# Low halves of the first network's gate and of six token blocks: another engine, and another order at the change of networks

**Profiler page.** The page is one execution under the profiler, slowest core; times in us unless marked ns, Lnnn a source line. Parts: engine busy times, 40 slices in busy tenths (PEclk is TensorE's granted clock), DMA queues, the critical chain, the costliest instruction groups (busy, mean ns, idle before and its releaser), DMA issues.

```text
span 895.9 us, 14212 instructions
## 1 busy us (share of the span) xinstructions
PE 876.3 (98%) x4560; PEld 735.1 (82%) x4560; DVE 606.6 (68%) x1122; ACT 410.2 (46%) x753; POOL 230.9 (26%) x285
## 2 busy tenths in 40 slices
PE   6999989999999999989999999999999999999998
PEld 3666668888888788877999999999999999999997
DVE  4666659988877898997656556565655566565555
ACT  5788856444775354854432332333134224313410
POOL 3855524222332423421201220220122022112100
PEclk9999999999999999999999999999999999999999
DMA  6133326000384000450414431541343145133303
GB/s 239 56 109 108 112 51 141 0 1 1 80 190 107 0 0 0 111 112 1 99 31 95 111 59 52 111 111 27 85 111 66 46 111 111 35 76 64 64 0 141
DMA packets 22981, 67.78 MB, mean 76 GB/s; under 512 B 4128, under 2 KB 4640, under 8 KB 22944
## 3 DMA queue, kind: packets, MB, share of 16 engines
q0 software_dynamic: 8896, 29.36, 18.1%
q1 hardware_dynamic: 13904, 37.58, 12.7%
q10 hardware_dynamic: 144, 0.39, 0.1%
HBM read 34.83 MB, written 3.15 MB: 42 GB/s over the span
## 4 chain that ended last, share of the span: by engine, by line
PE 89%; DVE 6%; issue 2%; ACT 2%; POOL 1%; DMA 0%; DVEq 0%; ACTq 0%
PE banks L821 29%; PE banks L749 25%; PE banks L579 12%; PE banks L720 12%; PE banks L625 4%; PE banks L606 4%; PE banks L666 3%; PE banks L636 1%; DVE pool L1321 1%; DVE x_lo L1376 1%; PE banks L677 1%; DVE pool L1331 1%; DVE pool L1324 1%; DVE pool L1344 1%; DMA prm<-params 0%
## 5 line engine op out<-in xcount | busy, mean ns | idle before, releaser
L1470 DVE SCALAR_TENSOR_TENSOR pool<-banks,p_norm,pool 128x512 f32<-128x512 f32 x180 | 133.5, 748 | 66.7 <-PE banks L821 64.9
L821 PE MATMUL banks<-w_hi,g_hi 128*128 128x512 f32 x384 | 149.4, 389 | 1.4 <-ACT pool L1082 1.4
L821 PE MATMUL banks<-w_hi,g_lo 128*128 128x512 f32 x384 | 150.6, 392 | 0.0
L821 PE MATMUL banks<-w_lo,g_hi 128*128 128x512 f32 x384 | 150.5, 392 | 0.0
L448 POOL TENSOR_TENSOR g_lo<-pool,g_hi 128x512 fp32r<-128x512 f32 x48 | 64.3, 1339 | 165.8 <-ACT g_hi L978 165.8
L517 POOL DMA_DIRECT2D w_lo<-w_sum x15 | 13.2, 877 | 317.7 <-ACT w_lo L999 317.5
L749 PE MATMUL banks<-x_hi,w_hi 128*128 128x384 f32 x256 | 86.1, 336 | 3.0 <-DVE x_lo L1376 3.0
L749 PE MATMUL banks<-x_hi,w_lo 128*128 128x384 f32 x256 | 86.0, 336 | 0.0
L749 PE MATMUL banks<-x_lo,w_hi 128*128 128x384 f32 x256 | 85.7, 335 | 0.0
L821 PEld LDWEIGHTS banks<-w_hi,g_hi 128*128 128x128 f32 x384 | 72.1, 188 | 15.5 <-issue 1.8
L821 PEld LDWEIGHTS banks<-w_hi,g_lo 128*128 128x128 f32 x384 | 72.0, 187 | 15.1
(11 more groups left out here) (129 smaller groups left out, 1860.9 us busy)
## 6 DMA issues: line engine op xcount, KB each, us to landing
w_raw<-weights SPq DMA_DIRECT2D x48, 512.0 KB, 4.3
w_lo<-w_raw POOLq DMA_DIRECT2D x44, 512.0 KB, 5.4
w_lo<-w_sum POOLq DMA_DIRECT2D x15, 384.0 KB, 4.0
pool<-kT SPq DMA_DIRECT2D x8, 400.0 KB, 4.7
pool<-v SPq DMA_DIRECT2D x8, 384.0 KB, 3.0
out<-pool SPq DMA_DIRECT2D x12, 256.0 KB, 2.0
pool<-qT SPq DMA_DIRECT2D x7, 384.0 KB, 4.0
pool<-qT ACTq DMA_DIRECT2D x1, 384.0 KB, 4.8
```

Of the source, the lines that this page charges most:

```text
L821: mm = pe.matmul(banks[:, bank, :], g[:, s, f * SUP + at:f * SUP + at + P], w_cols(w, p2 * SLOT + DOWN_AT[f], DM), start=(f == 0 and n == ...
L1470: dve.scalar_tensor_tensor(out=to, in0=d_bank, scalar=share, in1=to, op0=ALU.mult, op1=ALU.add)\
```

**Timings so far.**

| | before |
|---|---|
| median time | 897.06 us |
| profiled execution: its time, its span | 897.72 us, 895.9 us |
| TensorE busy | 876.3 us, 98% |
| VectorE busy | 606.6 us, 68% |
| ScalarE busy | 410.2 us, 46% |
| GpSimd busy | 230.9 us, 26% |
| start of the first network: second exp of step 0 ends; TensorE stands still | 124.8 us; 129.0 to 131.6 us |
| low half of the gate of step 1 done; down product of step 1 starts | 136.7 us; 139.0 us |
| one step of the first network on TensorE | 5.44 us (2.72 up, 2.72 down) |
| GpSimd low half of the gate, 48 of them | 1.34 us each |
| change of networks: TensorE stands still | 381.5 to 383.9 us |
| ScalarE copy, and VectorE subtraction, of 128x768 | 0.83 us; 0.95 us |

**Reference program.**

```python
scores = q @ k.T / sqrt(64), masked to 4 sinks and the last 128 positions   # 2 x 8 heads, 768 positions
x = softmax(scores) @ v                                                     # 1536 tokens x 512
h = x @ w_in                                                                # 512 -> 2048
x = (h * tanh(log(1 + exp(min(h, 20))))) @ w_out                            # 2048 -> 512 ("first network")
p = domain_probs / (domain_probs.sum(-1) + 1e-9)                            # 1536 x 4
out = sum over e of p[:, e] * (max(x @ w1[e], 0) @ w2[e])                   # 512 -> 1024 -> 512 ("second network")
```

**Modification.** GpSimd no longer makes the low half of the gate: VectorE does, in step s for the gate of step s-2, right after the minimum of step s; in step 1 the order is turned so that the first gate is finished first. The low halves of B22, T1, T2 and T3 of the first half of the tokens, and of B21 and B22 of the second, are no longer subtractions of VectorE: ScalarE writes a negative copy, and a DMA that GpSimd issues adds the source. T3 of the first half gets a buffer of its own. TensorE computes the first pair's product 2 (B21) before product 6 (T2). The sums of weights for pairs 0 and 1 wait for given steps of the gate, the first evictions by ScalarE come earlier, and other splits are reordered around the change of networks.

```diff
--- before.py
+++ after.py
@@ -26,7 +26,9 @@
 SLOT = 2 * WC + 6 * P
 A11, A12, S3, A22, S1, S2, S4 = 0, 2 * P, WC, WC + 2 * P, 2 * WC, 2 * WC + 2 * P, 2 * WC + 4 * P
 DOWN_AT = [4 * P, WC + 4 * P]
-B_ORDER = [["B11", "B21", "T1", "T2", "T3", "B22", "T4"], ["B11", "T2", "T1", "B21", "T3", "B22", "T4"]]
+HI_ORDER = [["B11", "B21", "B22", "T1", "T2", "T3", "T4"], ["B11", "B21", "B22", "T2", "T1", "T3", "T4"]]
+LO_ORDER = [["B11", "B21", "T4"], ["B11", "T2", "T1", "T3", "T4"]]
+ADDED = [["B22", "T1", "T2", "T3"], ["B21", "B22"]]
 T_ORDER = [["T1", "T2", "T3", "T4"], ["T1", "T2", "T3", "T4"]]
 BLOCKS = 7
 TILE_ORDER = [3, 4, 5, 0, 1, 2]
@@ -233,7 +235,9 @@
             n = T_ORDER[s].index(name)
             if s == 1:
                 return pool[:, SCORES_AT + n * SUP:SCORES_AT + (n + 1) * SUP]
-            return (t_first, t_second)[n % 2][:, :]
+            if name == "T3":
+                return pool[:, STAGE_AT + 2 * HALF:STAGE_AT + 4 * HALF]
+            return (t_second if name == "T2" else t_first)[:, :]
 
 
         keep_all = sb("keep_all", [P, QT, S], bf16, at=g_lo_at)
...
@@ -442,12 +448,6 @@
                 pl.wait_ge(w_neg_done, count - EARLY)
                 pl.dma_start(w_lo[:, slot, :], w_raw[:, raw, :], accum_op=ALU.add).then_inc(w_lo_in[raw], 16)
 
-            def gate_lo(s):
-
-                pl.wait_ge(g_hi_done, s + 1)
-                pl.tensor_tensor(g_slot(g_lo, s % G_RING), g_buf[:, s % 2, :],
-                                 g_slot(g_hi, s % G_RING).bitcast(f32), ALU.subtract).then_inc(mish_lo, 1)
-
             def attention(windowed):
                 width, _, _ = attention_plan(windowed)
...
                 pl.wait_ge(w_sum_done, 4 * p + 2)
-                pl.tensor_tensor(s4, a12, s2, ALU.subtract).then_inc(w_sum_done, 1)
+                _, a12, _, _ = raw_blocks(p)
+                pl.tensor_tensor(sums_of(p)[:, 2, :], a12, sums_of(p)[:, 1, :], ALU.subtract).then_inc(w_sum_done, 1)
+
+            def add_tokens(s, name, count):
+
+                pl.wait_ge(x_neg_done, count)
+                source = rows(t_temp(s, name)) if name[0] == "T" else x2_block(s, int(name[1]) - 1, int(name[2]) - 1)
+                pl.dma_start(rows(x_part(True, s, name)), source, accum_op=ALU.add).then_inc(x_added[s][name], 16)
 
             def add_sums(p):
 
@@ -525,34 +533,45 @@
 
             for t in range(NC * MISH):
                 for f in range(STEPS):
-                    if t > 0 or f > 0:
-                        gate_lo(t * STEPS + f - 1)
                     for k, _ in splits(t, f):
                         add_raw(k % STEPS, k % RAW, (t // NC) * STEPS + k + 1)
-                    if t == NC * MISH - 2 and f == 0:
-                        sum_first(0)
-                    if t == NC * MISH - 2 and f == 1:
-                        sum_second(0)
-                    if t == NC * MISH - 1 and f == 1:
-                        sum_first(1)
-                    if t == NC * MISH - 1 and f == 2:
-                        sum_second(1)
-                    if t == NC * MISH - 1 and f == LAG:
-                        add_tile(0, 0)
-                    if t == NC * MISH - 1 and f == LAG + 1:
-                        add_tile(0, 1)
-                    if t == NC * MISH - 1 and f == LAG + 2:
-                        add_sums(0)
-                    if t == NC * MISH - 1 and f == LAG + 3:
-                        add_tile(1, 0)
-            gate_lo(NC * MISH * STEPS - 1)
+            before_last, last = STEPS * (NC * MISH - 2), STEPS * (NC * MISH - 1)
+            pl.wait_ge(g_done, before_last + 4)
+            make_s1(0)
+            pl.wait_ge(g_done, before_last + 5)
+            make_s2(0)
+            pl.wait_ge(g_done, before_last + 6)
+            make_s3(0)
+            pl.wait_ge(g_done, before_last + 7)
+            make_s4(0)
+
+            pl.wait_ge(g_done, last)
+            make_s1(1)
+            pl.wait_ge(g_done, last + 1)
+            make_s2(1)
+            pl.wait_ge(g_done, last + 2)
+            make_s3(1)
+            pl.wait_ge(g_done, last + 3)
+            make_s4(1)
+            add_tile(0, 0)
+            add_tile(0, 1)
+            add_tokens(0, "B22", 1)
+            add_sums(0)
+            add_tokens(0, "T1", 2)
+            add_tokens(0, "T2", 3)
+            add_tokens(0, "T3", 4)
+            add_tile(1, 0)
             add_tile(1, 1)
             add_sums(1)
-
-            pl.wait_ge(xc_lo, 2 * BLOCKS)
+            add_tokens(1, "B21", 5)
+            add_tokens(1, "B22", 6)
+
+            pl.wait_ge(xc_lo, len(LO_ORDER[0]) + len(LO_ORDER[1]))
             for p in range(2, PAIRS):
-                sum_first(p)
-                sum_second(p)
+                make_s1(p)
+                make_s2(p)
+                make_s3(p)
+                make_s4(p)
                 add_sums(p)
                 add_tile(p, 0)
                 add_tile(p, 1)
@@ -753,8 +772,10 @@
                 mm.then_inc(prod_done, 1)
 
             def tokens_ready(p, s, name):
-                if isinstance(p, int) and p == 0:
-                    pe.wait_ge(xc_lo, BLOCKS * s + B_ORDER[s].index(name) + 1)
+                if isinstance(p, int) and p == 0 and name in ADDED[s]:
+                    pe.wait_ge(x_added[s][name], 16)
+                elif isinstance(p, int) and p == 0:
+                    pe.wait_ge(xc_lo, len(LO_ORDER[0]) * s + LO_ORDER[s].index(name) + 1)
 
             def product_1(p, turn, p2, s):
                 it = 2 * p + s
@@ -842,9 +863,9 @@
             last_steps = NC * MISH * STEPS - LAG
             product_1(0, FIRST // RAW, 0, 0)
             down(last_steps, STEPS - 3, None)
+            product_2(0, FIRST // RAW, 0, 0)
+            down(last_steps + 1, STEPS - 2, None)
             product_6(0, FIRST // RAW, 0, 0)
-            down(last_steps + 1, STEPS - 2, None)
-            product_2(0, FIRST // RAW, 0, 0)
             pe.wait_ge(g_done, NC * MISH * STEPS)
             product_5(0, FIRST // RAW, 0, 0)
             product_7(0, FIRST // RAW, 0, 0)
@@ -982,15 +1003,17 @@
                 if name[0] == "T":
                     act.wait_ge(t_made, 4 * s + T_ORDER[s].index(name) + 1)
                     act.wait_ge(up_done, STEPS * (NC * MISH - 1 + s))
-                    source = t_temp(s, name)
-                    act.activation(x_part(False, s, name), source, ACT.Copy).then_inc(xc_hi, 1)
+                    source = rows(t_temp(s, name))
                 else:
-                    chunks = NC if name != "B22" else NC + 1
-                    act.wait_ge(bank_out, CT * (chunks + 1 if s == 0 else NC * MISH))
-                    if s == 1:
+                    if s == 0:
+                        act.wait_ge(bank_out, CT * (NC + 2 if name == "B22" else NC + 1))
+                    else:
+                        act.wait_ge(bank_out, CT * (NC * MISH - 1) + 2 * int(name[1]))
                         act.wait_ge(down_done, NC * MISH * STEPS)
                     source = x2_block(s, int(name[1]) - 1, int(name[2]) - 1)
-                    act.activation(rows(x_part(False, s, name)), source, ACT.Copy).then_inc(xc_hi, 1)
+                act.activation(rows(x_part(False, s, name)), source, ACT.Copy).then_inc(xc_hi, 1)
+                if name in ADDED[s]:
+                    act.activation(rows(x_part(True, s, name)), source, ACT.Copy, scale=-1.0).then_inc(x_neg_done, 1)
 
             def split_sums(p, p2):
 
@@ -1012,6 +1035,8 @@
             for t in range(NC * MISH):
                 for f in range(STEPS):
                     s = t * STEPS + f
+                    if s == 1:
+                        gate_hi(0)
                     if s >= 1:
                         exponential(s)
                     act.wait_ge(n_done, s + 1)
@@ -1019,7 +1044,7 @@
                        .then_inc(l_done, 1)
                     act.wait_ge(l_done, s + 1)
                     act.activation(r_buf[:, s % 2, :], r_buf[:, s % 2, :], ACT.Exp, scale=-1.0).then_inc(r_done, 1)
-                    if s >= 1:
+                    if s >= 2:
                         gate_hi(s - 1)
                     split_hi(t, f)
                     if t == NC * MISH - 2 and f == LAG + 1:
@@ -1032,16 +1057,13 @@
                     if t == NC * MISH - 1 and f == LAG + 1:
                         act.wait_ge(down_done, STEPS * t + 2)
                         split_tile(0, FIRST // RAW, 0, 1)
+                        x_hi_of(0, "B22")
                     if t == NC * MISH - 1 and f == LAG + 2:
                         act.wait_ge(down_done, STEPS * t + 3)
                         split_sums(0, 0)
                         x_hi_of(0, "T1")
                     if t == NC * MISH - 1 and f == LAG + 3:
                         x_hi_of(0, "T2")
-
-                        act.wait_ge(down_done, STEPS * t + 4)
-                        split_tile(1, FIRST // RAW, 1, 0)
-                    if t == NC * MISH - 1 and f == LAG + 4:
                         x_hi_of(0, "T3")
 
             def copy_p1(it):
```

(90 more changed lines are left out.)

**Predicted.** TensorE was taken to bound the kernel at 5.44 us a step of the first network, so only waits and slow clock could be won: 0.8 + 0.7 + 1.8 + 1.2 + 0.3 = 4.8 us, from 897.1 to 892.3 us, range 887.5 to 896.8.

**Effect.** New time over old: 0.995, so faster.

The kernel takes 892.07 us, the median of 8 runs (888.78 to 893.72), against 896.64 us for the kernel before in its 8 runs (895.33 to 897.28). The ratio is 0.995, 95% interval 0.9935 to 0.9965: faster by 4.6 us. The profiled execution took 891.98 us, its span is 890.2 us.

A forecast was written before the change was run, and what follows sets the result against it.

The forecast's parts named there:

- the start: Start of first network: first down product's 2.6 us wait goes, but moves one step on, perhaps with slow clock; gain 0.8 us.
- the change of networks: T2's 2.4 us wait goes as B21's product comes first; up to 2 us wait for gate's low half stays; gain 1.8.
- the steady steps: VectorE takes the low half free, first polynomial operation falling from 998 towards 690 ns; accumulation's 1.1 us waits shrink by 0.7.
- the eviction: Change of networks: the 1.4 us wait for the first eviction goes, as that is queued earlier; gain 1.2 us.
- the small waits: The remaining small TensorE waits for x_lo, the low halves, give a gain of 0.3 us.

**Why the prediction was right.**

The forecast was 892.3 us, 4.8 us less than the 897.1 us known then; measured were 892.1 us and 4.6 us less. The direction and the total are right, but that the total is so close is luck: in the traces the terms for the start and the change of networks came out 2.2 us too large, those for the steady steps, the eviction and the small waits 2.3 us too small, and the errors cancel.

**The main cause.** The kernel is bound by TensorE, whose 5.44 us a step did not change. The gain is TensorE's idle time at a few places, and most of it lies behind the change of networks: there the queues of ScalarE and VectorE were reordered, so that the first evictions and the splits of the second half's token blocks come in time. In the traces TensorE gained 3.1 us there (1.66 us from the end of the first half's products to the start of the second half's, 1.45 us in the second half's products), and with ScalarE's old order put back the kernel took 896.1 us instead of 892.1, clear of the noise. In the traces 1.85 us of the 3.1 are the order itself (21.91 against 23.76 us for this stretch in two kernels without the adding DMAs, which took 890.6 and 892.7 us), 0.4 us are the DMAs, and 0.9 us come from neither; there VectorE reaches the second half's blocks about 1 us earlier. The move of the gate's low half from GpSimd to VectorE is a gain of its own: alone it gave 894.6 us against 896.7. But in the changed kernel the turned order of step 1 and a late copy by ScalarE eat most of what it wins at the start and at the change of networks, and giving the low half back to GpSimd there gave 892.95 us, with an interval that overlaps that of the change.

**Steady steps.** It was said that VectorE has room for a seventh operation, as its first polynomial operation would fall from 998 to about 690 ns and its idle time covers the rest, and that the waits at the accumulations would shrink by 0.7 us. The operation fell to 686 ns, the idle time from 26.0 to 17.1 us, and the waits of 1.1 us went altogether; the trace gains 1.37 us over these 236 us. With the low half alone moved, the accumulation still waited 1.1 us, and with it alone given back, 0.9 us: it takes both the move and something else of the change. The later sums of weights are the likely part; no run isolates them. The Trainium skill (SBUF — State Buffer, section on the two separate sides) says that a VectorE operation with two inputs in SBUF and a GpSimd operation that reads SBUF contend for one pair of ports, which the first to start holds for its whole instruction. The trace agrees: the polynomial operation, with two inputs in SBUF, takes 998 ns on average in the kernel where GpSimd's subtract runs beside it, 961 ns with that subtract put back, 686 ns without, while the minimum, whose input is in PSUM, takes 689 ns before and after.

**Start of the first network: 0.8 us forecast, 0.2 us gained in the trace.** The mechanism was as forecast: the first down product no longer waits, but the second low half comes late and the wait moves one step on, with slow clock behind it. It was put at 2.8 us, TensorE wanting the low half at 134.5 and getting it at 137.3 us; the trace shows 2.1 us. The slow clock, left as a maybe, came in this trace: twelve matmuls took 4.61 us, against 3.0 behind such a wait where the clock stayed up. The turned order of step 1 seems to be a loss against the plain one, which took 889.4 us (the intervals overlap; in its trace the start and the steady steps are 2.5 us shorter, and still 0.8 us shorter than in a trace of the turned order in which the clock stayed up); turning steps 2 to 4 as well took 888.5 us, clear of the change.

**Change of networks: the step that failed.** The forecast was that T2's wait of 2.4 us goes since B21's product comes first, and that a wait of up to 2 us for the gate's low half stays: 1.8 us gained. The trace gained 0.2 us. B21's product also needs ScalarE's copy of product 1 out of the bank, and that copy stands in ScalarE's queue behind the last gate and the new negative copies: TensorE waited 2.8 us for it. The copy was overlooked. With it put in front of the last ln the kernel took 890.8 us (the interval overlaps that of the change), and in its trace the first half's products took 15.5 us instead of 17.8. With the two products in their old order it took 891.8 us: beside the late copy and the adding DMAs the order of the products is worth nothing. What it is worth with the copy early is open.

**Eviction and small waits: under-sized.** 1.2 and 0.3 us were forecast, 1.66 and 1.45 us came. The view of waits of the kernel before names 1.4 us for the eviction and 0.6 us for the low halves there; the rest were gaps of TensorE in front of the second half's products 2, 7, 3 and 4 (0.2 to 0.5 us each in the timeline), which the view names in part or not at all, and they went as well.

**The adding DMAs.** The forecast charged them with ScalarE's negative copies in front of the last gate and credited them with nothing. Without them the kernel took 890.6 us, 1.5 us less, with an interval that overlaps; beside the early copy they cost nothing that can be measured (888.7 us with, 889.3 without). In the traces they lengthen the first half's products by 2.4 us while the copy is late and shorten the second half's by 0.4 us. And they make the old queue order dear: with it, a DMA issued at 404.4 us held TensorE up for 2.3 us, since these DMAs land 4 to 6 us after their issue.

What stays open: how much of the 4.6 us is the clock. The profile of the change has it fall at both changes of stage, as that of before has, with a mean clock of 0.996 over the span; profiles with one fall show 0.998 (0.996 in one where it lasted longer), those with none 1.00. Five of the change's eight executions showed 0.996 (891.7 to 893.7 us) and three 0.998 (888.8 to 892.2 us), so a fall fewer in some of them may be part of the gain, but only a profile of each would say where.

**What to carry over.**

In a kernel where one engine is busy 98% of the time, list its few waits and price each with the slow clock behind it; a change is worth what it does there, not what it takes off other engines. When a product is moved ahead, go through all of its waits, the bank's copy too, and look up where each releaser stands in its own engine's queue. Here a step made early by turning the order of one step only moved the wait to the next; turning four steps, or none, did better. Where whole times scatter by more than the terms of a sum, compare the same stretch of the trace from kernel to kernel.

**What the hardware showed.**

- The clock did not fall behind every wait. Behind waits of 2.3 to 3.0 us the granted clock went to 0.5, the lower of its two levels (1.2 GHz), for some microseconds. Behind waits of 1.2 to 1.9 us it stayed at 1.00. Behind the wait of 2.1 us at the start it fell in four kernels, the changed one among them, and stayed up in two, with the same code in front of it; behind one of 2.1 us at the change of networks it fell. Where it fell, the twelve matmuls behind the start's wait took 4.4 to 4.6 us, where it stayed up 3.0 us, and 2.72 us without a wait in front: the slow clock cost up to 1.6 us on top of the wait.
- With identical code in front of it, the first up product began between 114.90 and 117.71 us in 14 profiled executions.
- The changed kernel's six adding DMAs of 384 KB from SBUF to SBUF took 4.1 to 6.2 us from issue to landing, against 0.95 us of VectorE for the subtraction that they replace.
